# The first attention phases in another order, and four more phases normalised by VectorE

**Profiler page.** How to read it: one execution, slowest core, us unless ns; L and a number is a source line. 1 busy time by engine, 2 the same in 40 slices (tenths; PEclk the granted TensorE clock), 3 DMA queues, 4 the chain that set the end, 5 groups by cost and what they waited for, 6 DMA issues and landing times.

```text
span 665.0 us, 20095 instructions
## 1 busy us (share of the span) xinstructions
PE 612.6 (92%) x8189; PEld 494.0 (74%) x8189; DVE 436.0 (66%) x1260; ACT 275.6 (41%) x913; POOL 141.1 (21%) x297
## 2 busy tenths in 40 slices
PE   4667988989999999999999999999999999999972
PEld 3556777778888888787878778788888988984331
DVE  3847788858778787777686768677785444334223
ACT  5646655434544445433435433343443332230112
POOL 0335341623131332221211212121231000000000
PEclk9989899989999999999999999999999999998998
DMA  8684366575353592336463264652341799685958
GB/s 268 203 238 147 114 193 229 217 272 191 117 199 114 185 311 74 124 101 211 159 216 97 90 188 149 201 184 62 110 154 65 276 425 411 254 323 234 395 213 284
DMA packets 41196, 132.97 MB, mean 200 GB/s; under 512 B 5392, under 2 KB 11536, under 8 KB 39440
## 3 DMA queue, kind: packets, MB, share of 16 engines
q1 hardware_dynamic: 40352, 130.37, 57.3%
q10 hardware_dynamic: 752, 1.31, 0.6%
HBM read 118.55 MB, written 13.11 MB: 198 GB/s over the span
## 4 chain that ended last, share of the span: by engine, by line
PE 86%; DMA 4%; issue 3%; DVE 2%; ACT 2%; SPq 1%; ACTq 0%
PE banks L678 11%; PE banks L700 11%; PE banks L680 10%; PE banks L702 10%; PE banks L679 10%; PE banks L701 10%; PE banks L654 9%; PE banks L622 7%; DMA w_sb<-w 2%; PE banks L771 2%; ACT prob L904 1%; DMA v_sb<-v 1%; PE banks L717 1%; PE banks L758 1%; PE banks L728 1%
## 5 line engine op out<-in xcount | busy, mean ns | idle before, releaser
L1280 POOL TENSOR_SCALAR prob<-prob,inv 128x224 f32<-128x224 f32 (+7 forms) x240 | 120.6, 521 | 328.9 <-DVE inv L1065 328.9
L678 PE MATMUL banks<-x_hi,w_hi 128*128 128x384 f32 x384 | 135.8, 354 | 2.1 <-issue 1.4
L680 PE MATMUL banks<-x_hi,w_lo 128*128 128x384 f32 x384 | 129.9, 338 | 0.0
L679 PE MATMUL banks<-x_lo,w_hi 128*128 128x384 f32 x384 | 129.7, 338 | 0.0
L1090 DVE SCALAR_TENSOR_TENSOR g_full<-g_a 128x384 f32<-128x384 f32 x96 | 54.4, 567 | 100.3 <-ACT g_a L926 99.8
L700 PE MATMUL banks<-w_hi,g_hi 128*128 128x512 f32 x288 | 118.0, 410 | 1.9 <-issue 1.8
L926 ACT ACTIVATE g_a<-banks,small 128x384 f32<-128x384 f32 x96 | 55.9, 582 | 145.5 <-PE banks L680 145.5
L904 ACT ACTIVATE prob<-banks,shift 128x224 f32<-128x224 f32 (+8 forms) x264 | 102.2, 405 | 32.0 <-DVE shift L1034 25.4
L702 PE MATMUL banks<-w_hi,g_lo 128*128 128x512 f32 x288 | 115.0, 399 | 0.0
L701 PE MATMUL banks<-w_lo,g_hi 128*128 128x512 f32 x288 | 114.6, 398 | 0.0
L654 PEld LDWEIGHTS banks<-prob_t,v_sb 64*64 64x64 f32 x3328 | 59.9, 139 | 34.3 <-issue 31.1
(11 more groups left out here) (113 smaller groups left out, 607.1 us busy)
## 6 DMA issues: line engine op xcount, KB each, us to landing
w_lo<-w_scr SPq DMA_DIRECT2D x40, 512.0 KB, 3.2
w_hi<-w_scr SPq DMA_DIRECT2D x40, 512.0 KB, 4.5
w_sb<-w SPq DMA_DIRECT2D x7, 2048.0 KB, 12.2
qk_sb<-qk SPq DMA_DIRECT2D x32, 384.0 KB, 5.2
w_sb<-w SPq DMA_DIRECT2D x21, 512.0 KB, 9.0
v_sb<-v SPq DMA_DIRECT2D x48, 192.0 KB, 4.4
v_sb<-v SPq DMA_DIRECT2D x32, 288.0 KB, 4.4
w_raw<-w_mlp SPq DMA_DIRECT2D x16, 512.0 KB, 6.0
```

The lines of the kernel that those rows point to most:

```text
L678: pe.matmul(o, wh, xh, start=(c == 0), stop=False)
L679: pe.matmul(o, wh, xl, start=False, stop=False)
L680: mm = pe.matmul(o, wl, xh, start=False, stop=(c == DC - 1))
L1280: pool.tensor_scalar(v_, v_, inv[:, s, hd, n:n + 1], 1.0, ALU.mult, ALU.mult).then_inc(s_norm, 1)
```

**Old kernel.**

| what | before |
|---|---|
| time, median of 3 runs | 662.6 us (661.93 to 664.97) |
| the profiled execution: its time, its span | 666.3 us, 665.0 us |
| TensorE busy | 612.6 us (92%) |
| VectorE busy | 436.0 us (66%) |
| ScalarE busy | 275.6 us (41%) |
| GpSimd busy | 141.1 us (21%) |
| chain that ended last | TensorE 86%, DMA 4%, issue 3%, VectorE 2%, ScalarE 2% |

**Computes.**

```python
def _attn_ref(q, k, v):                      # (4, 8, 576, 64), blocks of 64
    scores = np.matmul(q, k.transpose(0, 1, 3, 2)) / np.sqrt(D)
    scores = np.where(block_i >= block_j, scores, -1e9)
    attn = np.exp(scores - np.max(scores, axis=-1, keepdims=True))
    attn = attn / (np.sum(attn, axis=-1, keepdims=True) + 1e-09)
    return np.matmul(attn, v)
...
    x = attn_out.transpose(0, 2, 1, 3).reshape(B * S, H * D)       # 2304 x 512
    h = x @ w_in                                                   # d_ff 2048
    g = np.where(h >= 1, h, np.where(h <= -1, 0.0, (h + 1) ** 2 / 4))
    x = g @ w_out
    # then the soft mixture of 8 experts, 4 slots each
```

**Change tried.** It has three parts. Phase 4 has its scores at tick 6 instead of 5, and with them everything behind it a tick later, but both heads' exponentials in the tick of the scores; on TensorE its scores come behind the product of phase 3 (tick 6), and VectorE and ScalarE finish phase 3's `x_lo` and `x_hi` ahead of its maxima and exponentials. At tick 4 VectorE turns phase 2 ahead of the sums and the normalising of phase 3, as it did for phase 1 at tick 3. And the phases of two pairs, 4 to 7, are treated as `paired`: their maxima are three wide reductions instead of six, and VectorE normalises them in three operations in place of twelve by GpSimd.

```diff
-            SC.append(a if k < 0 else M0 - 2 if k == 0 else M0 - 3 + ...)
+            SC.append(a if k < 0 else M0 - 1 if k == 0 else M0 - 3 + ...)
...
-                exps_at.setdefault(SC[a] if early(a) else SC[a] + 1 + hd, []).append((a, hd))
+                exps_at.setdefault(SC[a] if a <= PRO_PHASES else SC[a] + 1 + hd, []).append((a, hd))
...
+        paired = lambda a: PHASE[a][-1][3] == (0, 1, 2)
...
# TensorE
+                if t == M0 - 1:
+                    times_v(pv_at[t])
                 if t in scores_at:
                     scores(scores_at[t])
...
-                if t in pv_at and t != PRO_PHASES:
+                if t in pv_at and t not in (PRO_PHASES, M0 - 1):
                     times_v(pv_at[t])
# ScalarE
+                if t == M0 - 1:
+                    copy_x(pv_at[t])
                 for a, hd in exps_at.get(t, []):
                     exps(a, hd)
-                if t in pv_at:
+                if t in pv_at and t != M0 - 1:
                     copy_x(pv_at[t])
# VectorE, maxima
-                if early(a):
+                if paired(a):
                     for n in range(BOTH):
                         dve.tensor_reduce(blocks_of(own, s)[:, :, :, n], both(bank[:, b0:b0 + 2, :], n), AX.X,
                                           ALU.max, negate=True).then_inc(s_own, 1)
+                else:
+                    for n, (m, b, c0) in enumerate(ITEMS[a]):
+                        dve.tensor_reduce(own[:, s, :, n], bank[:, b0:b0 + 2, c0:c0 + keys_of(b)], AX.X,
+                                          ALU.max, negate=True).then_inc(s_own, 1)
# VectorE, taken out of sums (early phases) and made a function
+            def normalise(a):
+                s = a % 2
+                dve.wait_ge(s_inv, INVERTED(a))
+                for n in range(BOTH):
+                    v_ = both(prob_of(a)[:, :, :], n)
+                    by = blocks_of(inv, s)[:, :, :, n].unsqueeze(3).to_broadcast([P, 2, 2, keys_of(n)])
+                    dve.tensor_tensor(v_, v_, by, ALU.mult).then_inc(s_norm, 1)
# VectorE, ticks
-                if t in scores_at:
+                if t in scores_at and t != M0 - 1:
                     maxima(scores_at[t])
-                if t == PRO_PHASES - 1:
+                if t in turn_at and t in (PRO_PHASES - 1, PRO_PHASES):
                     turn(turn_at[t])
                 if t in sums_at:
                     sums(sums_at[t])
-                if t in turn_at and t != PRO_PHASES - 1:
+                    if paired(sums_at[t]):
+                        normalise(sums_at[t])
+                if t in turn_at and t not in (PRO_PHASES - 1, PRO_PHASES):
                     turn(turn_at[t])
                 if t in pv_at:
                     split_x(pv_at[t])
+                if t == M0 - 1:
+                    maxima(scores_at[t])
# GpSimd
-                if t in sums_at and not early(sums_at[t]):
+                if t in sums_at and not paired(sums_at[t]):
                     normalise(sums_at[t])
```

More of the change, by code:

```diff
@@ L221, in build @@
             k = a - PRO_PHASES
-            SC.append(a if k < 0 else M0 - 2 if k == 0 else M0 - 3 + (4 * k if k < 8 else 32 + (k - 8) * 121 // 35))
+            SC.append(a if k < 0 else M0 - 1 if k == 0 else M0 - 3 + (4 * k if k < 8 else 32 + (k - 8) * 121 // 35))
         early = lambda a: a < PRO_PHASES
@@ L334, in build @@
         BOTH = 3
-        assert all(bs == (0, 1, 2) for parts in PHASE[:PRO_PHASES] for _, _, _, bs in parts)
-        OWN = counted((a, n) for a in range(PHASES) for n in range(BOTH if early(a) else NB[a]))
-        ALL_OWN = lambda a: OWN[a, (BOTH if early(a) else NB[a]) - 1]
+        paired = lambda a: PHASE[a][-1][3] == (0, 1, 2)
+        assert all(paired(a) for a in range(PRO_PHASES))
+        OWN = counted((a, n) for a in range(PHASES) for n in range(BOTH if paired(a) else NB[a]))
+        ALL_OWN = lambda a: OWN[a, (BOTH if paired(a) else NB[a]) - 1]
         OTHER = lambda a: 4 * (a + 1 - PRO_PHASES)
@@ L342, in build @@
         ALL_EXPED = lambda a, hd=1: EXPED[a, hd, NB[a] - 1]
-        NORMED = counted((a, n) for a in range(PHASES) for n in range(BOTH if early(a) else 2 * NB[a]))
-        ALL_NORMED = lambda a: NORMED[a, (BOTH if early(a) else 2 * NB[a]) - 1]
+        NORMED = counted((a, n) for a in range(PHASES) for n in range(BOTH if paired(a) else 2 * NB[a]))
+        ALL_NORMED = lambda a: NORMED[a, (BOTH if paired(a) else 2 * NB[a]) - 1]
         XMAX = lambda a: bank[:, bank_of["scores", a, 0], 448:448 + 2 * MAX_NB]
@@ L1015, in maxima @@
                                           ALU.max, negate=True).then_inc(s_own, 1)
+                else:
+                    for n, (m, b, c0) in enumerate(ITEMS[a]):
+                        dve.tensor_reduce(own[:, s, :, n], bank[:, b0:b0 + 2, c0:c0 + keys_of(b)], AX.X,
+                                          ALU.max, negate=True).then_inc(s_own, 1)
+                if early(a):
                     dve.wait_ge(s_xmax, a + 1)
@@ L1022, in maxima @@
                     return
-                for n, (m, b, c0) in enumerate(ITEMS[a]):
-                    dve.tensor_reduce(own[:, s, :, n], bank[:, b0:b0 + 2, c0:c0 + keys_of(b)], AX.X,
-                                      ALU.max, negate=True).then_inc(s_own, 1)
                 dve.wait_ge(s_own, ALL_OWN(a))
@@ L1048, in sums @@
                     dve.reciprocal(inv[:, s, :, :], inv[:, s, :, :]).then_inc(s_inv, 1)
[L1049 to L1053, removed]
                     return
```

**Effect.** The kernel now needs 0.85% more time.

| what | before | after |
|---|---|---|
| median of 12 runs each | 665.07 us (661.93 to 666.87) | 669.24 us (667.36 to 674.0) |
| ratio, 95% interval | | 1.0085 (1.0057 to 1.0113) |
| the profiled execution: its time, its span | 666.3 us, 665.0 us | 668.79 us, 667.5 us |
| TensorE, VectorE, ScalarE, GpSimd busy | 612.6, 436.0, 275.6, 141.1 us | 611.9, 440.1, 275.2, 122.4 us |

The kernel became slower, by 5.6 us as the ratio has it (3.8 to 7.5 us on 665); the medians are 4.2 us apart. Single executions of one kernel spread over 5 us here and over 8.5 us in a later, longer series of the kernel before (662.5 to 671.0 us), so the two profiled ones, 2.5 us apart, have to be read by stretches and not by their ends.

A forecast was written before the change was run, and what follows sets the result against it. An attention pipeline until 38 us, then a stream of MLP matmuls bounds the kernel; VectorE must keep up until 100 us. About 1 us for phase 4's chain plus 0.4 for normalising: +1.4 on 662.6, so 664.0 us, range 660.5 to 667.0.

The forecast's parts named there:

- VectorE's normalising: Phases 4 to 7: 1.09 us each on VectorE, four times; idle time pays for two, the rest partly lands on TensorE: +0.4 us.
- The idle time that was to pay for it: Phase 4's turn waited 2.20 us for GpSimd; filling that wait was to pay for two normalisations on VectorE.
- Its base, 662.6 us: The time of the kernel before, to which the prediction added +1.4 us.
- No gain from the earlier turns: Product of phase 3, before the MLP stream: it waits 3.14 us for load V, so earlier turns of phases 2 and 3 gain nothing.
- Phase 4's chain behind that product: From 36.92 us, behind phase 3's product, to 45.4 us, where scores of phase 5 wait: second matmul step about 1 us later.
- The rival that was named: Load V of phase 3 lands some 3 us sooner, VectorE gains from quiet GpSimd: about 659 us; faster by over 0.5%: 0.08.

**Why the prediction was wrong: VectorE's normalising was put at 0.4 us, and in the new order it cost some 6.**

**The main cause.** The change gives VectorE more to do in a stretch in which its work is on the path. A gate is the step of the MLP between its two matmuls; between the second and the seventeenth gate VectorE was busy for 74.82 of 89.93 us before and for 80.23 of 93.31 us after: 5.4 us more work in a stretch 3.4 us longer, with the same 1082 matmuls. That such work lies on the path was shown with the kernel before alone: four times 1.09 us of multiplications that nobody reads, given to VectorE in that stretch, made it 1.07% slower (0.61 to 1.53%), 5.6 us of it by the seventeenth gate, and the products with V of phases 5, 6 and 7 each waited about 1.1 us longer. Over all nine kernels, counted from the first MLP matmul to the seventeenth gate, VectorE was busy for 79.4 us before, for 82.3 with the normalising alone and 83.0 with the new order alone, neither of which moved the time, and for 83.5 to 87.4 us in the five kernels that were slower (the whole change, three variants of it, and the kernel before with the unread multiplications). That is one trace of each; it fits a limited slack that both parts of the change draw on, and does not prove it.

**The step that failed: normalising on VectorE, put at +0.4 us.** The prediction counted 4.4 us of work against 2.2 us of idle time, let 0 to 2 us through and added 0.4 to a sum of +1.4. The new order without the normalising and without the wide maxima measured 0.9997 of the kernel before, with them 1.0085: in that order they cost about 0.9%, some 6 us (3 to 9 us, an estimate from the two intervals). In the old order they measured nothing (1.0003). The traces show the same direction with smaller sizes. In the old order the part brought 2.2 us of VectorE work, VectorE's idle time between the two gates fell from 15.1 to 13.5 us, and the stretch became 0.6 us longer. In the new order it brought 2.4 us, the idle time fell only from 13.9 to 13.1, and the stretch became 1.6 us longer (93.31 against 91.72). The idle time that was to pay for it, 2.20 us in which VectorE waited for GpSimd's phase 4, had moved: in the new order phase 4's turn has no such wait, and VectorE waits 2.22 us earlier on, for a weight copy of ScalarE. The prediction priced the normalising on the old order's rows. Its base, 662.6 us from three executions, also lay 2.5 us below the median of twelve; that is no step of the mechanism.

**No gain from the earlier turns: right.** The prediction said that the product of phase 3 waits for its load of V, so that turning earlier buys a longer wait. Its wait grew from 3.14 to 4.87 us and it began at 35.72 instead of 35.20. With only phase 2 turned earlier, the first MLP matmul moved by 0.36 us.

**Phase 4's chain behind that product, +1 us: right in size, in part by luck, and blind to what it displaces.** The prediction had the scores of phase 5 at 45.4 us (its terms add up to 45.5), and they came at 45.04; the second gate came 0.97 us later, 0.75 us of which was already there at the first MLP matmul. Two errors offset each other: the product of phase 3 ended 0.5 us later, and phase 4's maxima and shift took 2.1 us and not 3.0, since the change makes the maxima three wide reductions. What the prediction put at nothing is the VectorE work that this chain pushes back. ScalarE does twelve exponentials and a weight copy ahead of the first gate (3.65 and 0.95 us in the chain of waits), VectorE gets that gate 3.8 us later, and the maxima of phase 5, done by 49 us before, end at 52.9, behind the second gate. With the new order alone there were 3.0 us more of VectorE work behind that gate and the stretch was 1.8 us longer. By itself this did not show in the time, 0.9997 (0.9965 to 1.0029), so it does not explain the loss alone.

**A small repair inside the change gives nothing back.** With phase 4 turned ahead of the sums of phase 5, its product waited 0.90 us instead of 3.26 and the next one 3.46 instead of none; the time stayed 1.02% above the kernel before. With the first gate put back between the exponentials, one wait went, and the time stayed 0.73% above. When a wait moves and the sum stays, the engine behind the waits may be short of time and not of a better place.

**TensorE's clock makes the waits dearer and the sum uneven.** The product of phase 4 took 1.72 us behind its wait of 3.26 us, at a granted clock of 0.50 (1.2 GHz); the one of phase 6 took 1.00 behind 1.60 us, at 1.00 (2.4 GHz). Phase 7's took 1.00 behind 2.83 us, and the matmuls after it, up to 101.3 us, ran at a granted clock of 0.52. Between the two gates the granted clock was 0.98 before, 0.96 after, and 1.00 with the order alone, where TensorE's busy time was 2.9 us below the whole change's. So waits and lost time don't match one to one.

**The rival that was named did not come.** It wanted the load of V some 3 us sooner and VectorE helped by a quiet GpSimd. The product started 0.5 us later. The quiet helps single operations (the scaled copies in phase 6's maxima took 0.75 us instead of 1.00), but not the sum.

**What stays open.** Taken alone, each part measured no change of the time, 0.9997 (0.9965 to 1.0029) for the order and 1.0003 (0.9966 to 1.0040) for the normalising, and the whole measured 1.0085 (1.0057 to 1.0113). The traces have 1.9 us for each part and 3.6 us for the whole from the first MLP matmul to the seventeenth gate, so there the parts nearly add up, and about 2 us of the measured 5.6 are not found in one place. Single executions of one kernel spread by 5 to 8.5 us, and the traces differ in the start of the first matmul (37.1 to 39.9 us) and in a wait at 141 to 150 us. The intervals leave room for parts that add up only near their upper ends (0.29 and 0.40%, against at least 0.57%); a loss that appears when both take the same slack fits them better, and was not tested by itself. Taking VectorE work out of the changed kernel was tried only by giving it to GpSimd, and that raised VectorE's busy time. Whether the late start of phase 4 costs something beyond the VectorE work that it displaces was not settled either.

**What to carry to other kernels.**

Take busy times between two marks that both versions have, and not over the whole span: VectorE was at 66% of the span and at 83% of this stretch. The shares alone don't tell which engine sets the time, for TensorE was at 89% there; giving an engine work that nobody reads does, and here it cost about the work's length or more (7.1 us, 4.1 to 10.2, for 4.4 us of work). Price the parts of a change together, on the idle gaps that the other parts leave: two parts that cost nothing measurable alone cost 0.85% together. When one wait is removed and another of the same size appears, look for the engine behind both.

**What the runs showed of the hardware that was not expected.**

- VectorE slows beside GpSimd by the kind of operation. Beside GpSimd's subtraction of two tensors in SBUF, VectorE's normalising took 2.37 us instead of 1.09 (with four more weight splits on GpSimd) and the last step of the gate 1.11 instead of 0.56 (with the change), while the maxima, which read PSUM, took 1.07 against 1.09. The Trainium skill, "SBUF — State Buffer", section "Who interferes with whom", says that a VectorE instruction with two SBUF inputs contends with a GpSimd instruction that reads SBUF and that `tensor_reduce` on trn2 never does: the traces agree in both. The small copies behind the maxima, with one input in SBUF, slowed too, to 1.87 us from 0.75. So giving four weight splits to an idle GpSimd raised VectorE's busy time from 85.50 to 87.35 us instead of lowering it. The new order had a little of this as well, since it brings GpSimd's splits beside the first gate and phase 5's maxima. The rows are those of the kernel after:

```profile
39.14 1.09 DVE L1019 TENSOR_REDUCE own<-banks 128x4 f32<-128x128 f32 x3 [0.43 <-PE banks L623]
40.26 0.75 DVE L1036 TENSOR_SCALAR other<-own 32x12 f32<-32x12 f32 x4
...
45.92 3.44 POOL L1301 TENSOR_TENSOR w_lo<-w_raw,w_hi 128x256 fp32r<-128x256 f32 x4 [12.85 <-ACT w_hi L923]
49.65 2.80 POOL L1301 TENSOR_TENSOR w_lo<-w_raw,w_hi 128x256 fp32r<-128x256 f32 x4 [0.29 <-ACT w_hi L923]
49.70 1.07 DVE L1019 TENSOR_REDUCE own<-banks 128x4 f32<-128x128 f32 x3
50.80 1.87 DVE L1036 TENSOR_SCALAR other<-own 32x12 f32<-32x12 f32 x4
```

- In five of the nine traces TensorE waits at one of the first MLP matmuls of the second layer, between 141 and 150 us, for 1.77 to 3.34 us, with nothing in the trace that releases it, at a DMA share of 0.79 to 1.00 during the wait. In the kernel before the granted clock was 0.50 from 143.5 to 145.5 us, half a microsecond behind that wait. The wait of 1.77 us and the nine matmuls behind it, 3.6 us where the same nine took 2.2 a step later, are more than enough for the 2.49 us by which the profiled execution before was slower from the seventeenth gate on. The wait comes with the kernel before, with either part of the change alone and with phase 4 of the changed kernel turned sooner, and it is absent from the whole change and from a kernel in the old order, so the change has no visible part in it; its cause is open.
